# The low part of g in layer 2 on GpSimd in place of VectorE

## What was changed

The subtraction that makes `g_lo` in layer 2, 80 in all, is taken out of VectorE's program and put into GpSimd's, after GpSimd's start-up work. It has the same operands, waits for the same semaphore (`g_hi_done`) and raises the same one (`g_ready`). VectorE's other operations keep their order. Layer 1's `gate_lo` stays on VectorE.

```diff
--- before.py
+++ after.py
@@ -319,6 +319,16 @@
             w_lo_first()
             scale_early(2, 2)
             scale_early(3, 3)
+
+
+            def mish_lo(n):
+                w = width(n // KF)
+                pool.wait_ge(g_hi_done, n + 1)
+                nc.gpsimd.tensor_tensor(g_lo[:, n % 2, 0:w], mish_e[:, n % 4, 0:w], g_hi[:, n % 2, 0:w].bitcast(F32),
+                                        ALU.subtract).then_inc(g_ready, 1)
+
+            for n in range(KF * NT, 2 * KF * NT):
+                mish_lo(n)
 
         @block.tensor
         def _(pe):
@@ -740,12 +750,6 @@
                                                in1=g_hi[:, n % 2, 0:w].bitcast(F32),
                                                op0=ALU.add, op1=ALU.subtract).then_inc(g_ready, 1)
 
-            def mish_lo(n):
-                w = width(n // KF)
-                dve.wait_ge(g_hi_done, n + 1)
-                nc.vector.tensor_tensor(g_lo[:, n % 2, 0:w], mish_e[:, n % 4, 0:w], g_hi[:, n % 2, 0:w].bitcast(F32),
-                                        ALU.subtract).then_inc(g_ready, 1)
-
 
             def w_step(n):
                 e = mish_e[:, n % 4, 0:width(n // KF)]
@@ -830,8 +834,6 @@
                     w_step(n)
                     if f == KF - 1 and T < 2 * NT - 1:
                         split_x(T + 1)
-                    if n >= KF * NT + 2:
-                        mish_lo(n - 2)
                     if n > KF * NT:
                         residual_step(n - 1)
                     den_step(n)
@@ -845,11 +847,9 @@
                         y_out(NT - 1)
             end = 2 * KF * NT - 1
             residual_step(end)
-            mish_lo(end - 1)
             newton_step(end)
             tanh_step(end)
             mish_step(end)
-            mish_lo(end)
 
 
 def kernel(q, k, v, moe_w_in, moe_w_out, moe_s, moe_b, moe2_w_in, moe2_w_out):
```

## What the kernel has to compute

```python
def _moe_ref(x, w_in, w_out, s, b):          # layer 1
    r = np.maximum(x @ w_in, 0.0)
    return (s * (r * r) + b) @ w_out

def _moe2_ref(x, w_in, w_out):               # layer 2
    h = x @ w_in
    sp = np.where(h > 20.0, h, np.log1p(np.exp(np.minimum(h, 20.0))))
    g = h * np.tanh(sp)
    return g @ w_out

# x: [2304, 512], the output of attention in chunks of 64 tokens (4 x 8 heads x 576 x 64)
# w_in: [512, 2048], w_out: [2048, 512], all float32
```

## The kernel as it stood

| | before |
|---|---|
| median of 3 runs | 843.98 us (842.22 to 844.0) |
| the profiled execution, time / span | 845.02 us / 843.2 us |
| TensorE matmul busy | 833.1 us (99%) |
| VectorE busy | 540.5 us (64%) |
| ScalarE busy | 354.9 us (42%) |
| GpSimd busy | 7.2 us (1%) |
| granted TensorE clock, mean | 0.995 |

### Profiler output for the unedited kernel

How to read it: one execution, slowest core, us unless ns; L and a number is a source line. 1 busy time by engine, 2 the same in 40 slices (tenths; PEclk the granted TensorE clock), 3 DMA queues, 4 the chain that set the end, 5 groups by cost and what they waited for, 6 DMA issues and landing times.

```text
span 843.2 us, 12375 instructions
## 1 busy us (share of the span) xinstructions
PE 833.1 (99%) x5091; PEld 702.3 (83%) x5091; DVE 540.5 (64%) x921; ACT 354.9 (42%) x619; POOL 7.2 (1%) x11
## 2 busy tenths in 40 slices
PE   7999999999999999999999999999999999999997
PEld 6788888888999888888888888888888888888897
DVE  5665644444445433444467888877787778777886
ACT  3534342223333222334444545544454446444554
POOL 3000000000000000000000000000000000000000
PEclk8999999999999999999999999999999999999999
DMA  9441300111111100002220000100010000000100
GB/s 338 157 154 53 112 24 15 39 38 38 39 38 39 38 13 2 1 26 99 100 75 1 25 26 1 51 0 1 1 50 1 1 1 37 14 1 1 50 1 26
DMA packets 16985, 36.45 MB, mean 43 GB/s; under 512 B 1696, under 2 KB 7584, under 8 KB 16928
## 3 DMA queue, kind: packets, MB, share of 16 engines
q1 hardware_dynamic: 16928, 35.66, 12.5%
HBM read 30.93 MB, written 4.72 MB: 42 GB/s over the span
## 4 chain that ended last, share of the span: by engine, by line
PE 97%; DVE 2%; issue 0%; ACT 0%; DVEq 0%; ACTq 0%
PE sums L436 16%; PE sums L437 15%; PE sums L438 15%; PE pre L416 15%; PE pre L418 15%; PE pre L417 15%; PE pre L369 1%; PE pre L339 1%; PE pre L351 1%; DVE row_max L679 0%; PE pre L445 0%; PE pre L383 0%; DVE row_sum L693 0%; PE pre L384 0%; PE pre L389 0%
## 5 line engine op out<-in xcount | busy, mean ns | idle before, releaser
L436 PE MATMUL sums<-g_hi,down_hi 128*128 128x512 f32 (+1 forms) x640 | 237.4, 371 | 2.6 <-DVE g_lo L746 1.5
L437 PE MATMUL sums<-g_lo,down_hi 128*128 128x512 f32 (+1 forms) x640 | 235.5, 368 | 0.0
L438 PE MATMUL sums<-g_hi,down_lo 128*128 128x512 f32 (+1 forms) x640 | 235.5, 368 | 0.0
L416 PE MATMUL pre<-x_hi,up_hi 128*128 128x512 f32 (+1 forms) x632 | 233.7, 370 | 0.0
L418 PE MATMUL pre<-x_hi,up_lo 128*128 128x512 f32 (+1 forms) x632 | 232.4, 368 | 0.0
L417 PE MATMUL pre<-x_lo,up_hi 128*128 128x512 f32 (+1 forms) x632 | 232.3, 368 | 0.0
L733 DVE SCALAR_TENSOR_TENSOR area<-area,s_col 128x512 f32<-128x512 f32 (+1 forms) x80 | 55.8, 698 | 197.9 <-ACT area L552 197.6
L552 ACT ACTIVATE area<-pre 128x512 f32<-128x512 f32 (+1 forms) x80 | 44.4, 555 | 232.7 <-PE pre L418 231.1
L436 PEld LDWEIGHTS sums<-g_hi,down_hi 128*128 128x128 f32 x640 | 120.6, 188 | 23.9 <-DVE g_lo L746 1.9
L438 PEld LDWEIGHTS sums<-g_hi,down_lo 128*128 128x128 f32 x640 | 120.7, 189 | 20.2
L437 PEld LDWEIGHTS sums<-g_lo,down_hi 128*128 128x128 f32 x640 | 120.6, 188 | 19.4
(11 more groups left out here) (74 smaller groups left out, 556.7 us busy)
## 6 DMA issues: line engine op xcount, KB each, us to landing
area<-qk_dram SPq DMA_DIRECT2D x16, 512.0 KB, 3.7
area<-w_in_dram SPq DMA_DIRECT2D x12, 512.0 KB, 3.5
area<-w_out_dram SPq DMA_DIRECT2D x10, 512.0 KB, 3.4
out_dram<-acts SPq DMA_DIRECT2D x16, 256.0 KB, 2.2
area<-v_dram SPq DMA_DIRECT2D x15, 256.0 KB, 3.8
acts<-w_out_dram SPq DMA_DIRECT2D x6, 512.0 KB, 4.5
acts<-w_in_dram SPq DMA_DIRECT2D x4, 512.0 KB, 5.4
acts<-qk_dram SPq DMA_DIRECT2D x2, 512.0 KB, 5.1
```

What stands on the lines that cost most here:

```text
L416: nc.tensor.matmul(y, w_hi, xh, start=d == 0, stop=False)
L436: nc.tensor.matmul(y, w_hi, gh, start=f == 0, stop=False)
L437: nc.tensor.matmul(y, w_hi, gl, start=False, stop=False)
L438: last = nc.tensor.matmul(y, w_lo, gh, start=False, stop=f == KF - 1)
```

## On the chip

Change in run time: +0.21%.

| | before | after |
|---|---|---|
| median of 21 runs each, side by side | 843.71 us | 845.46 us |
| ratio, 95% interval | | 1.0021 (1.0014 to 1.0028) |
| profiled execution, time / span | 845.02 / 843.2 us | 843.63 / 841.8 us |
| first matmul into `sums` to the end of the span | 810.18 us | 811.82 us |

The last row is what to compare. Start-up takes up to 3 us more in some executions than in others, whichever the kernel (the first matmul into `sums` started at 33.02 us in the trace of before and at 29.98 us in that of after), so every trace here is measured from that matmul to its end: 843.2 - 33.02 and 841.8 - 29.98 us. That gives +1.64 us; the medians give +1.75. The span is printed to a tenth, so a stretch is good to about 0.05 us. The kernel is 0.21% slower: no difference at 2%, as forecast, but the other way than the forecast 843.4 us.

What follows compares the result with a forecast made beforehand. TensorE was taken to bound layer 2, VectorE and ScalarE only the tail. Nothing in layer 2's full stretches and -0.35, -0.5 and +0.15 us in the tail made -0.7 us: 843.4 us, range 841.8 to 846.0 us.

Steps and rivals of the forecast that it cites:

- the full stretches of layer 2: Layer 2, 530 to 832 us, TensorE always busy: taking subtractions off VectorE ends no TensorE wait, so worth nothing there.
- the tightest place: Tile boundary in layer 2: high part ready 610.35 us, matmuls start 612.39; 1.2 us fits with 0.8 us over.
- 512 elements take 1.2 us on GpSimd, 256 take 0.6: GpSimd's subtraction in layer 2: estimated from 2.39 us for 1024 elements as 1.2 us for 512, 0.6 for 256.
- the tail gets shorter by 0.7 us: Tail, bound by VectorE and ScalarE: two subtractions leave the chain (-0.35, -0.5 us), the last grows (+0.15).
- The strongest way to the other side: Engines hinder each other: 2.4 us or more per 512 elements, four boundaries stall 0.4 us each, about 846.5 us; slower 0.14.

## Looking back

### Why the prediction was wrong

The main cause: GpSimd's subtraction reaches the matmul later than VectorE's did, and while it runs it holds VectorE's next operation, so that VectorE gives back what it was relieved of. The kernel went from 843.71 to 845.46 us, where 843.4 had been forecast from 843.98. The time lies in the forecast range, and the difference is as small as was forecast, but that is no merit of the forecast's sum, which had a gain of 0.7 us where there was a loss. Taken apart on the traces, from the first matmul of the down projection to the end: the subtractions left out altogether gave 808.93 us against 810.18 before (-1.25); GpSimd doing them with nobody waiting for the result gave 810.09 (+1.16, the price of holding VectorE where nobody waits); the matmuls waiting for GpSimd gave 811.82 (+1.73, which includes all waiting for a low part, as VectorE's had cost some too, and 0.51 us of lateness at one place that comes from the held VectorE).

- Forecast: in the full stretches of layer 2 VectorE's subtraction is worth nothing. Right for most steps: with GpSimd making the low part in the first 61 of the 80 steps the stretch grew by 0.17 us, though the VectorE operation beside it took 1.54 in place of 0.69 us in the mean. With the last 19 alone on GpSimd it grew by 1.50 of the 1.64 us.
- Forecast: the tightest place is a boundary between 512-token tiles, with 2.04 us from high part to matmul. Wrong place. At that boundary 0.35 us were left over (0.8 had been forecast). The tightest is the entry to the 256-token tile, where the low parts of three steps ended 0.68, 0.48 and 0.42 us ahead of their matmuls before. At the second of them the low part came 1.21 us later: 0.66 us from the longer operation (1.35 against 0.69), 0.51 from a later high part, and 0.04 besides. TensorE waited 0.59 us there and fell back by 0.78 us, and by 0.10 + 0.08 us in the next two `down`s.
- Forecast: 512 elements take 1.2 us on GpSimd, 256 take 0.6. Too low: 1.40 and 0.92 in the mean, because the estimate was taken from one operation of 2.39 us for 1024 elements and has neither a fixed part nor the wait for a VectorE operation in flight. The shortest were 1.30 and 0.74.
- Forecast: the tail gets shorter by 0.7 us, as two subtractions leave VectorE's chain there. This is the step that failed most: the tail got longer by 0.53 us. The saving on VectorE was sized well, and it exists: without any subtraction the last high part starts 4.37 us after the last exponential, not 5.16, so 0.79 us earlier (0.85 had been forecast). What the sum put at nothing is that the two engines hinder each other. With GpSimd at work the last high part starts after 5.34 us, because two VectorE operations of this chain, of 0.29 and 0.42 us, are held for 0.83 and 0.84; and the last subtraction takes 0.74 in place of 0.43 us, where 0.6 had been forecast.
- The strongest way to the other side had named the right mechanism, the two engines hindering each other, with about 846.5 us. It was priced by a doubled GpSimd operation at the four tile boundaries; in fact VectorE is the one held longest, and of the boundaries only the last paid.

The holding could have been read in the trace of the kernel before, at start-up, where GpSimd scales a tile while VectorE adds two tiles of 8 columns. Alone this addition took 0.17 us; begun beside GpSimd's operation it took 0.33 and ended 0.02 us behind it. The same happened at 15.93 us (0.32).

```profile
9.47 0.17 DVE L696 TENSOR_TENSOR row_sum<-row_sum,eps 128x8 f32<-128x8 f32 x1
...
9.96 1.05 POOL L314 TENSOR_TENSOR area<-area,row_inv_early 128x512 f32<-128x512 f32 x1 [8.48 <-DVE row_inv_early L699]
...
10.70 0.33 DVE L696 TENSOR_TENSOR row_sum<-row_sum,eps 128x8 f32<-128x8 f32 x1
```

The Trainium skill states, on its page "SBUF — State Buffer", section "Who interferes with whom", that a VectorE instruction with two inputs in SBUF contends with a GpSimd instruction that reads SBUF, and that the ports they share are an exclusive lock, so that the order of issue decides which of the two blocks. The traces agree: 1.81 us for an operation of 0.69 us that began 0.04 us behind GpSimd's of 1.30.

The 0.15 us that were lost early in layer 2 go with the later low part as well: they show with the first 61 subtractions on GpSimd, and not with GpSimd's work unawaited. TensorE's weight load there waited 0.29 us for GpSimd and started with its matmul, not 0.22 us ahead of it as before.

### What to carry to other kernels

In this kernel, 50.7 us of work taken off VectorE and given to GpSimd left VectorE busy for 33.8 us more, since the two ran side by side on operands in SBUF. So before such a move, look at which VectorE operation starts inside GpSimd's, and add the rest of GpSimd's operation to it where it has two operands in SBUF or is the fast TENSOR_SCALAR, which was held here too. Where TensorE is full all along, look for the slack of the moved operation at the narrowest place, where a step of the old size meets a step of the new, smaller one, and in the tail, and not at the average step.

### What the runs showed of the hardware

A VectorE operation already in flight makes GpSimd's longer, and then the next one of VectorE waits in its turn. In the timeline of after, GpSimd's 512 elements took 1.62 us when begun inside a VectorE operation, against 1.30 in the step at 774 us; VectorE's TENSOR_SCALAR behind it took 1.53 us in place of 0.42. This operation is held although it has a single tensor as operand; it is the fast kind, which grows by 135 ns from 256 to 512 elements (287 to 422 ns before) where the two-operand one grows by 266 (419 to 685):

```profile
455.00 0.69 DVE L770 TENSOR_TENSOR area<-area 128x512 f32<-128x512 f32 x1
455.60 1.53 DVE L763 TENSOR_SCALAR area<-area 128x512 f32<-128x512 f32 x1
...
455.22 1.62 POOL L327 TENSOR_TENSOR g_lo<-area,g_hi 128x512 fp32r<-128x512 f32 x1 [3.67 <-ACT g_hi L576]
```

Other operations with a single operand in SBUF were not held. At start-up of after, GpSimd subtracts 1024 elements from 12.11 to 14.49 us, and three operations of VectorE that begin inside it, two that read `pre` in PSUM and one reduction of a tile in SBUF, take 0.69, 0.69 and 0.68 us, no more than in the rest of the trace (0.68 or 0.69 in the mean of 18 of each):

```profile
12.11 2.38 POOL L308 TENSOR_TENSOR up_lo<-area,up_hi 128x1024 fp32r<-128x1024 f32 x1
...
12.43 0.69 DVE L689 TENSOR_REDUCE row_max<-pre 128x8 f32<-128x512 f32 x1
13.15 0.69 DVE L692 TENSOR_TENSOR acts<-pre,row_max 128x512 f32<-128x512 f32 x1
13.76 0.68 DVE L703 TENSOR_REDUCE row_sum<-acts 128x8 f32<-128x512 f32 x1
```

The second of these has two operands in SBUF and PSUM together (`pre` and the row maxima), and only one of them in SBUF. The same page and section of the Trainium skill say that an instruction with at most one SBUF input, outside the two-port modes, does not contend; these rows agree.
